# The channel product of a spectral mixing layer in seven block products instead of eight

## The edit

The 512 x 512 weights and the 512 x 576 activations of a batch are taken as 2 x 2 blocks (256 channels; 288 tokens). Seven products of a "form" (a block of the weights, or a sum of blocks: `FORMS` = 7, of 256 x 256) with a "part" (a block of `u`, or a sum of blocks: 256 x 288) replace the eight block products. GpSimd makes four sums of weight blocks once; DVE makes four sums of activation blocks for every batch, ACT makes the high half and GpSimd the low half of each of the seven parts. Each product is two halves (`h`) of 2 x 3 matmuls. Products 6, 7 and 4 are accumulated in PSUM onto the bank of product 1, product 3 onto the bank of product 5. Between them ACT copies the running sum out (`p1`, `p16`, `p167`), and DVE adds those copies to the banks of products 2 and 5 before it finishes a block. The order on PE is 1 (batch 0), and for each batch 5, 6, 2, 7, 1 (of the next batch), 4, 3.

All eight mix blocks of batch 3 now follow those of batch 2 at once, and after them the channel products of all four batches run without other TensorE work between them. `u` has two sets of buffers; the parts of batches 0 and 1 are made during the mix blocks of batch 3, those of batches 2 and 3 during the channel products of batches 1 and 2. `w_in` and `w_sp` are split during the channel products, `w_out` after the first `up`; the low half of `w_in` moves from DVE to GpSimd. The gated values `g` have a buffer of their own.

```diff
-        order += [("channel", 0), ("u", 1, 0), ("u", 1, 1), ("o", 0)]
-        order += [("mix", B - 1, j) for j in range(NB)]
-        order += weigh("in") + weigh("sp") + [("load_bias",), ("channel", 1), ("u", 2, 0), ("u", 2, 1)]
+        order += [("part", 0, k) for k in range(FORMS)]
+        for j in range(NB):
+            order += [("mix", B - 1, j)] + ([("part", 1, j)] if j < FORMS else [])
+        ins, sps = iter(range(pieces["in"])), iter(range(pieces["sp"]))
+        order += [("product", 0, 1)]
+        for b in range(B):
+            for k, p in enumerate((5, 6, 2, 7, 1, 4, 3)):
+                if p > 1 or b + 1 < B:
+                    order.append(("product", b + (p == 1), p))
+                if 0 < b < B - 1:
+                    order.append(("part", b + 1, k))
+                w = next(ins, None) if b == 0 or k == 0 else None
+                order += weigh("in", w) if w is not None else []
+                w = next(sps, None) if (b == 2 and k in (1, 4)) or b == 3 else None
+                order += weigh("sp", w) if w is not None else []
+                order += [("o", 0)] if b == B - 1 and k == 5 else []
+        order.append(("load_bias",))
         for b in range(B):
             order += [("otail", b)] if b % 2 == 0 else []
             order.append(("up", b))
-            if b + 2 == B:
-                order.append(("o", b + 1))
+            order += [("o", b + 1)] if b + 1 < B else []
+            order += weigh("out") if b == 0 else []
             order += [("spatial", b), ("out", b)]
-            if b + 2 < B:
-                order += [("o", b + 1), ("channel", b + 2)]
-                order += [("u", b + 3, 0), ("u", b + 3, 1)] if b + 3 < B else []
...
+            def product_out(b, p):                                        # ACT
+                for h in range(2):
+                    act.wait_ge(channel_done, multiplied(b, p, h))
+                    to, freed, done = {1: (p1, 0, p1_ready), 6: (p16, 6, p16_ready), 7: (p167, 2, p167_ready)}[p]
+                    if b:
+                        act.wait_ge(o_ready, (b - 1) * NB + freed + h + 1)
+                    nc.scalar.copy(to[:, h, :], bank((1, b, h))[:, 0:HALF]).then_inc(done, 1)
...
+            def product_sum(b, p):                                        # DVE
+                for h in range(2):
+                    if p == 4:
+                        dve.wait_ge(channel_done, multiplied(b, 4, h))
+                        finish(b, 2 + h, 0, bank((1, b, h))[:, 0:HALF])
+                        continue
+                    if p == 2:
+                        dve.wait_ge(u_lo_ready, (b + 1) * FORMS)
+                        dve.wait_ge(p1_ready, 2 * b + h + 1)
+                        dve.wait_ge(channel_done, multiplied(b, 2, h))
+                        held, src, nth, c, n = p1, (2, b, h), 0, h, 0
+                    if p == 7:
+                        dve.wait_ge(p167_ready, 2 * b + h + 1)
+                        held, src, nth, c, n = p167, (5, b, h), 2, 2 + h, 1
+                    if p == 3:
+                        dve.wait_ge(p16_ready, 2 * b + h + 1)
+                        dve.wait_ge(channel_done, multiplied(b, 3, h))
+                        held, src, nth, c, n = p16, (5, b, h), 4, h, 1
+                    nc.vector.tensor_tensor(held[:, h, :], bank(src)[:, 0:HALF], held[:, h, :], ALU.add).then_inc(added, 1)
+                    dve.wait_ge(added, 6 * b + nth + h + 1)
+                    finish(b, c, n, held[:, h, :])
...
-            def channel(b):
-                for j, (n, c) in enumerate(blocks):
-                    out = free(("channel", b * NB + j))
-                    pe.wait_ge(u_lo_ready, 2 * b + n + 1)
-                    product(out[:, 0:HALF], [(both(W["ch"], every, k, column(c)), both(u, every, k, tokens(n)))
-                                             for k in range(KD)]).then_inc(channel_done, 1)
+            def multiply(b, p):                                           # PE
+                form, part = FORM_OF[p]
+                into = {1: 1, 6: 1, 7: 1, 4: 1, 5: 5, 3: 5, 2: 2}[p]
+                pe.wait_ge(u_lo_ready, b * FORMS + PART_ORDER.index(part) + 1)
+                for h in range(2):
+                    if p in (1, 5, 2):
+                        free((p, b, h))
+                    if p == 6:
+                        pe.wait_ge(p1_ready, 2 * b + h + 1)
+                    if p == 7:
+                        pe.wait_ge(p16_ready, 2 * b + h + 1)
+                    if p == 4:
+                        pe.wait_ge(p167_ready, 2 * b + h + 1)
+                        pe.wait_ge(added, 6 * b + 2 + h + 1)
+                    if p == 3:
+                        pe.wait_ge(added, 6 * b + 2 + h + 1)
+                    product(bank((into, b, h))[:, 0:HALF], [(both(W["ch"], every, form, k, column(h)), both(u[b % 2], every, part, k, every))
+                                                            for k in range(2)], first=(p == into), onto=(p != into)).then_inc(channel_done, 1)
```

More of the change, by code:

```diff
@@ L41 @@
 HALF = S // 2
+QUARTER = DM // 2
+FORMS = 7
+FORM_OF = {1: (0, 0), 2: (1, 1), 3: (6, 2), 4: (2, 6), 5: (3, 3), 6: (4, 4), 7: (5, 5)}
+PART_ORDER = (0, 3, 4, 1, 5, 6, 2)
 FF = 512
@@ L51, in weight_columns @@
     at, where = 0, {}
-    for name, tiles, width in (("theta", KD, DM), ("tok", NZ, S), ("ch", KD, DM), ("out", KD, DM),
-                               ("in", KD, 2 * FF), ("sp", NS, S), ("bias", 1, S)):
+    for name, tiles, width in (("theta", KD, DM), ("tok", NZ, S), ("ch", KD, DM), ("in", KD, 2 * FF),
+                               ("sp", NS, S), ("out", KD, DM), ("bias", 1, S)):
         where[name] = (at, tiles, width)
@@ L159, in build @@
         W = {name: parts("w_" + name) for name in pieces if pieces[name]}
-        xs, z, u, o, vn = parts("xs"), parts("z"), parts("u"), parts("o"), parts("vn")
-        g = [o, o, u, u]
+        xs, z, o, g, vn = parts("xs"), parts("z"), parts("o"), parts("g"), parts("vn")
+        u = [parts("u0"), parts("u1")]
+        part_sum, form_sum = [m["part_sum0"], m["part_sum1"]], m["form_sum"]
+        p1, p16, p167 = m["p1"], m["p16"], m["p167"]
         gtail, otail, vtail = parts("gtail"), parts("otail"), parts("vtail")
@@ L193, in build @@
         mixed, u_ready, u_hi_ready, u_lo_ready = (sem(n) for n in ("mixed", "u_ready", "u_hi_ready", "u_lo_ready"))
+        form_summed, form_hi_ready, form_lo_ready, part_summed = (
+            sem(n) for n in ("form_summed", "form_hi_ready", "form_lo_ready", "part_summed"))
+        p1_ready, p16_ready, p167_ready, added = (sem(n) for n in ("p1_ready", "p16_ready", "p167_ready", "added"))
         channel_done, o_ready, o_hi_ready, o_lo_ready = (sem(n) for n in ("channel_done", "o_ready", "o_hi_ready", "o_lo_ready"))
@@ L237, in weigh, with forms @@
             return made
+        def forms(*which):
+            made = [("form", k) for k in which]
+            if FORMS - 1 in which:
+                made += [("load_w", j + STAGES) for j in chunk_of["ch"]]
+            return made
         order = [("load_qk", 0), ("load_qk", 1), ("load_qk", 2), ("load_v", 0), ("load_mask",), ("load_v", 1)]
@@ L282, in build, with multiplied, all_multiplied @@
             order.append(("up", b))
-            if b + 2 == B:
-                order.append(("o", b + 1))
+            order += [("o", b + 1)] if b + 1 < B else []
+            order += weigh("out") if b == 0 else []
             order += [("spatial", b), ("out", b)]
-            if b + 2 < B:
-                order += [("o", b + 1), ("channel", b + 2)]
-                order += [("u", b + 3, 0), ("u", b + 3, 1)] if b + 3 < B else []
+        products = [(b, p) for what, *key in order if what == "product" for b, p in [key]]
+        def multiplied(b, p, h):
+            return 2 * products.index((b, p)) + h + 1
+        def all_multiplied(b):
+            return max(multiplied(b, p, 1) for p in FORM_OF)
         ON_DVE = range(6, 10)
@@ L321, in use @@
             last_user[i] = (freed, count)
-        per_batch = {"channel": [("channel", o_ready, NB)], "up": [("h", h_ready, NB)],
+        per_batch = {"up": [("h", h_ready, NB)],
                      "spatial": [("spatial", g_ready, NB)]}
@@ L337, in build @@
                     use(at, ("mix", k), u_ready, k + 1)
+            if what == "product" and key[1] in (1, 5, 2):
+                b, p = key
+                for h in range(2):
+                    use(at, (p, b, h), o_ready, b * NB + {1: 4, 5: 6, 2: 0}[p] + h + 1)
             if what == "out":
@@ L376, in g_places, with raw_part, raw_form @@
             return places
+        def raw_part(b, n):
+            if n < 3:
+                c, half = ((0, 0), (2, 0), (2, 1))[n]
+                return xT[:, c:c + 2, b, tokens(half)]
+            return part_sum[b % 2][:, n - 3]
+        def raw_form(n):
+            first = chunk_of["ch"][0] % STAGES
+            if n < 3:
+                k, c = ((0, 0), (2, 0), (2, 1))[n]
```

(119 more changed lines are left out.)

63 lines of the change are left out of this document (31 added, 32 removed).

## The program it belongs to

```python
# first layer
theta = x @ w_theta                      # 512 x 512
zr, zi = x * np.cos(theta), x * np.sin(theta)
y = einsum('ts,bsd->btd', w_tok_r, zr) + einsum('ts,bsd->btd', w_tok_i, zi)
u = x + y
x = u + np.maximum(u @ w_ch, 0.0)        # the channel product, 512 x 512
# second layer
h = np.maximum(x @ w_in, 0.0)            # 512 x 1024
u, v = h[..., :512], h[..., 512:]
v_n = (v - mean(v)) / sqrt(var(v) + 1e-6)
v_s = einsum('ts,bsd->btd', w_spatial, v_n) + b_spatial[None, :, None]
out = (u * v_s) @ w_out                  # 512 x 512
```

## The kernel as it stood

| | us |
|---|---|
| time, median of 3 (lowest to highest) | 525.84 (525.12 to 526.12) |
| the profiled execution | 527.78 |
| its span | 526.0 |
| TensorE (PE) busy | 509.7 (97%) |
| DVE busy | 272.3 (52%) |
| ScalarE (ACT) busy | 228.2 (43%) |
| GpSimd (POOL) busy | 96.3 (18%) |
| share of the chain that ended last on PE | 91% |

### One profiled run, no edit

One profiled execution on the slowest core, in us unless ns is written; L12 is line 12 of the kernel. 1 busy time (PEld: TensorE's weight loads), 2 busy tenths in 40 slices (PEclk: granted clock), 3 DMA queues, 4 the chain that ended last, 5 costly groups with the idle time before them and its releaser, 6 DMA issues.

```text
span 526.0 us, 10135 instructions
## 1 busy us (share of the span) xinstructions
PE 509.7 (97%) x4281; PEld 461.9 (88%) x4281; DVE 272.3 (52%) x507; ACT 228.2 (43%) x401; POOL 96.3 (18%) x67
## 2 busy tenths in 40 slices
PE   8879989999999999999999999999999999999996
PEld 4758888889989998899999899898998989989995
DVE  5889458566666414685316726156160462806260
ACT  2788715457553644762006552323233036224221
POOL 1576913017300460313005000000000000000000
PEclk9899999999999999999999999999999999999999
DMA  8896245005400100203004000200002000020002
GB/s 292 263 264 186 82 134 173 2 1 166 135 2 0 47 24 1 80 2 81 1 0 155 24 1 0 81 2 0 1 1 98 3 2 0 1 82 0 1 7 94
DMA packets 14285, 32.73 MB, mean 62 GB/s; under 512 B 1696, under 2 KB 2080, under 8 KB 14240
## 3 DMA queue, kind: packets, MB, share of 16 engines
q1 hardware_dynamic: 13952, 31.79, 20.2%
q10 hardware_dynamic: 288, 0.30, 0.2%
HBM read 27.36 MB, written 4.72 MB: 61 GB/s over the span
## 4 chain that ended last, share of the span: by engine, by line
PE 91%; DVE 3%; DMA 3%; POOL 1%; ACT 1%; issue 0%; DVEq 0%
PE psum L918 27%; PE psum L920 26%; PE psum L919 26%; PE psum L910 3%; PE psum L897 2%; PE psum L884 2%; DMA vv<-v_dram 2%; PE psum L1004 2%; PE psum L948 1%; DVE probs L683 1%; DVE rowmax L679 1%; PE psum L877 1%; DMA near<-near_dram 1%; POOL z_lo L458 1%; DVE den L688 1%; POOL probs L447 0%
## 5 line engine op out<-in xcount | busy, mean ns | idle before, releaser
L918 PE MATMUL psum<-w_tok_hi,z_hi 128*128 128x288 f32 x288 | 87.2, 303 | 2.3 <-POOL z_lo L458 1.1
L919 PE MATMUL psum<-w_tok_lo,z_hi 128*128 128x288 f32 x288 | 84.8, 294 | 0.0
L920 PE MATMUL psum<-w_tok_hi,z_lo 128*128 128x288 f32 x288 | 84.8, 294 | 0.0
L918 PEld LDWEIGHTS psum<-w_tok_hi,z_hi 128*128 128x128 f32 x288 | 54.0, 188 | 3.9 <-issue 1.4
L919 PEld LDWEIGHTS psum<-w_tok_lo,z_hi 128*128 128x128 f32 x288 | 54.1, 188 | 0.0
L920 PEld LDWEIGHTS psum<-w_tok_hi,z_lo 128*128 128x128 f32 x288 | 54.0, 188 | 0.0
L458 POOL TENSOR_TENSOR z_lo<-trig,z_hi 128x1152 fp32r<-128x1152 f32 (+2 forms) x13 | 32.1, 2473 | 60.0 <-ACT z_hi L536 59.9
L745 DVE TENSOR_TENSOR xT<-psum,xT 128x288 f32<-128x288 f32 x32 | 14.5, 455 | 50.6 <-PE psum L920 50.6
L918 PE MATMUL psum<-w_sp_hi,vn_hi 128*128 128x288 f32 x128 | 38.5, 301 | 0.0
L919 PE MATMUL psum<-w_sp_lo,vn_hi 128*128 128x288 f32 x128 | 37.7, 295 | 0.0
L919 PE MATMUL psum<-o_lo,w_in_hi 128*128 128x288 f32 x128 | 37.7, 295 | 0.0
(11 more groups left out here) (147 smaller groups left out, 1225.1 us busy)
## 6 DMA issues: line engine op xcount, KB each, us to landing
qk<-qk_dram SPq DMA_DIRECT2D x24, 416.0 KB, 4.2
vv<-v_dram SPq DMA_DIRECT2D x24, 288.0 KB, 4.4
stage<-w_dram SPq DMA_DIRECT2D x20, 256.0 KB, 3.0
out_dram<-result SPq DMA_DIRECT2D x16, 256.0 KB, 2.0
stage<-w_dram SPq DMA_DIRECT2D x14, 288.0 KB, 6.6
out_dram<-result SPq DMA_DIRECT2D x4, 128.0 KB, 2.3
bias<-w_dram SPq DMA_DIRECT2D x1, 288.0 KB, 2.8
near<-near_dram ACTq DMA_DIRECT2D x1, 224.0 KB, 4.1
```

The lines of the kernel that those rows point to most:

```text
L918: nc.tensor.matmul(out, sh, mh, start=(first and i == 0), stop=False)
L919: nc.tensor.matmul(out, sh, ml, start=False, stop=False)
L920: last = nc.tensor.matmul(out, sl, mh, start=False, stop=(final and i == len(steps) - 1))
```

## Timing with the edit

The edit cost 1.9% of the run time.

| | before | after |
|---|---|---|
| time, median (lowest to highest), us | 525.91 (525.12 to 526.12) | 536.29 (535.57 to 537.04) |
| the profiled execution; its span, us | 527.78; 526.0 | 537.04; 535.2 |
| TensorE (PE) busy, us; mean clock | 509.7; 0.997 | 507.0; 0.990 |
| DVE / ACT / GpSimd busy, us | 272.3 / 228.2 / 96.3 | 297.5 / 246.5 / 161.4 |

The ratio is 1.0192, interval 1.0174 to 1.0209: slower by 10 us.

What follows compares the result with a forecast made beforehand. TensorE was taken to bound the kernel where the change acts. 525.8 - 6.2 for removed matmuls + 3 for hand-overs = 522.6 us, 8 times in 10 between 519.6 and 526.6; faster by over 0.2% 0.74.

Steps and rivals of the forecast that it cites:

- A matmul of 288 columns costs 0.13 us, and 48 fewer save 6.2 us: Channel products on TensorE: 48 of 384 matmuls removed, all on the path, at 0.13 us each, saving 6.2 us.
- Taking the first channel product from between the mixes costs nothing: Mixes of batch 3: its first low half is done before the moved product began at 232.8 us, so no cost.
- DVE has 9.1 us of work per batch, ACT 6.5 and GpSimd 10.0, all below PE's 10.9 or with a batch of lead: Added work beside the channel products: each engine's time per batch stays below TensorE's 10.9 us or has a batch of lead.
- Hand-overs cost about 1 us in each of batches 1 and 2, 1 to 1.3 in batch 3, 0.8 at the first `up`; together 3: Waits around products 7 and 4 and at the first `up`: 3.5 us together, 3 less what the queues absorb.
- The strongest way to end slower: Batches 2 and 3: GpSimd and DVE slow each other, 3 us lost in each, 528 us; slower by over 0.2% 0.14.

## Looking back

### Why the prediction was wrong

**The measured outcome and its cause.** The kernel became slower by 10.4 us (ratio 1.0192). The matmuls took what was saved off, but the stretch of the channel products grew from 50.9 to 61.9 us, where its 336 matmuls need 44.5. The main cause is a ring of waits between DVE and GpSimd while the operands ("parts") of batches 2 and 3 are made during the products. DVE must not finish product 2 of a batch before all seven low halves of that batch are made on GpSimd; GpSimd's low halves wait for DVE's sums, which stand in DVE's queue behind the product sums of the batch before; and those run late, because a finish with two SBUF inputs takes 993 ns beside a busy GpSimd instead of 450. PE stands at the end of the ring: it stood idle for 11.8 us, 9.0 of them until an addition of DVE and 2.8 until a low half of GpSimd, and lost another 3.8 us at half the clock behind these gaps. What shows it: with the parts of batches 2 and 3 (the late parts) left out the stretch was 48.3 us; with everything computed, the full wait moved to product 7's finishes, the sums of the additions kept in PSUM and batch 2's sums made early, it was 48.4, and the kernel took 524.22 us instead of 536.29. Each of the three edits alone gave 2.7, 4.5 and 3.6 us, the first two together 8.4. One link was not tested alone: the kernel lets the low half of the second summed part wait for the fourth sum, which it does not read, and GpSimd stood there for 3.50 us in batch 2 and 3.91 in batch 3.

**A matmul of 288 columns costs 0.13 us, and 48 fewer save 6.2 us.** Right: where PE had no gap, matmuls were issued 0.1325 us apart, 50.9 us for 384 and 44.5 for 336; and with all three edits there is a gap of only 0.3 and one of 0.5 us between products.

**Taking the first channel product from between the mixes costs nothing.** Right: in the kernel after, PE went from the mixes of batch 2 through those of batch 3 to the products without a gap from 232.8 to 259.9 us.

**DVE has 9.1 us of work per batch, ACT 6.5 and GpSimd 10.0, all below PE's 10.9 or with a batch of lead.** This is the step that failed, by a price and by its waits. First the price: the finish was taken at 0.45 us from a row whose input was PSUM, while six of eight finishes in the new kernel have both inputs in SBUF; 22 of them averaged 993 ns, 12 us more in all. With 0.54 more on six finishes, DVE has 12.3 us per batch and not 9.1, over PE's 10.9, and its sums too took 1.33 and 0.75 us on average where 0.7 was set. The Trainium skill, "SBUF — State Buffer", section "SBUF: two separate sides", has the rule for it: such a DVE operation and a GpSimd operation that reads SBUF exclude each other for a whole instruction; the trace agrees. Second the waits: the kernel has DVE wait at product 2 for all seven low halves, and GpSimd's low halves for DVE's sums, and the working left both out. Its "batch of lead" fits PE, which needs one part at a time. DVE stood at product 2 for 2.69 and 5.48 us, at two of the four batches (some 1.8 of the 5.48 us went by before product 2 had its result), and GpSimd 12.5 us for sums.

**Hand-overs cost about 1 us in each of batches 1 and 2, 1 to 1.3 in batch 3, 0.8 at the first `up`; together 3.** These terms add up to 3.8 to 4.1 us, not to the 3.5 that the prediction gave before it took 0.5 off. The mechanism that it gave for batches 1 and 2, ACT's copy of product 7's bank held up by a sum of DVE, and DVE's addition behind the copy, is in the trace: PE stood before and in product 4 for 0.58 us in batch 1, and for 1.57 and 1.08 in batch 2, where the sum itself came late. In batch 3 it was 5.12 us for 1 to 1.3, by the ring; with the late parts left out it was 1.73 there, and 0.31 at `up`. With all three edits it was 0.34 in batch 2, 0.51 in batch 3 and 2.0 at `up`: 2.9 us, near the 3 in sum but not place by place.

**The strongest way to end slower: GpSimd and DVE slow each other, GpSimd's parts come late, and every product of batch 3 waits; 528 us.** This had the right direction, with a chance of 0.14 for all that is slower, and came out 8 us too low (its own terms add up to 528.6). GpSimd and DVE did slow each other and the low halves came late, but not every product of batch 3 waited: product 1 did for 2.79 us and product 4 for 5.12, while 5, 6, 2 and 7 began without a gap. It had no feedback from GpSimd to DVE in it, and no clock: after the idle time PE ran at a granted clock of 0.50 twice, 8.1 us in all for the work of 4.2.

### What to carry to other kernels

A scheme that saves an eighth of the matmuls of a product moves its price to the engines that make the operands; where TensorE is the bound, the question is no longer how much work they have, but whether their queues wait on each other. Read every new wait of the diff for all engines, and ask of each what else stands behind it in that engine's queue. Put a wait where the buffer is overwritten, not at the start of the group, ask of each wait whether the instruction behind it reads what it waits for, and keep one operand of DVE's two-input operations in PSUM when GpSimd is busy beside it.

### What the runs showed of the hardware

- One and the same VectorE operation on 128x288 float32 took 450 to 456 ns with an input in PSUM, GpSimd running or not, and 993 ns on average (up to 1.71 us) with both inputs in SBUF beside GpSimd. With GpSimd idle it took 0.46 us: where the late parts were left out, GpSimd stood idle from 278.2 to 291.4 us, and all six finishes with two SBUF inputs in that time took 0.46.
- Around the channel products, TensorE's granted clock fell to 0.50 (1.2 GHz) with idle times of 2.74, 3.10, 3.26, 4.17, 5.12 and 5.97 us, and with 2.79, 1.57 and 1.08 us in a row. It stayed at 1.00 after single ones of 0.3 to 2.0 us, and after 2.26 and 0.91 in a row. Elsewhere it fell after less: where the late parts were left out, at 35 us, after 1.04 and 1.95 us. In the changed kernel it was low for 3.3 and 4.8 us of full work: the idle time of 5.12 us cost about 2.3 us more than itself.
